# The first four tiles of a recurrent attention: outputs written in the projection's layout, half loads from two queues, later state updates

**Profile.** The page is one execution under the profiler, slowest core; times in us unless marked ns, Lnnn a source line. Parts: engine busy times, 40 slices in busy tenths (PEclk is TensorE's granted clock), DMA queues, the critical chain, the costliest instruction groups (busy, mean ns, idle before and its releaser), DMA issues.

```text
span 677.5 us, 14918 instructions
## 1 busy us (share of the span) xinstructions
PE 669.6 (99%) x5577; PEld 568.0 (84%) x5577; DVE 433.1 (64%) x764; ACT 279.3 (41%) x448; POOL 193.8 (29%) x179
## 2 busy tenths in 40 slices
PE   8989999999999999999999999999999999999998
PEld 6868888888888888888888888888899999999998
DVE  7598775454545555454644434467788888888873
ACT  3554444232333234233432234444445555555552
POOL 8663343043403342233303301000132333333310
PEclk9899999999999999999999999999999999999999
DMA  8535542133302440222203220130144444444431
GB/s 238 179 98 157 171 134 79 40 114 91 87 0 81 106 120 18 80 83 81 82 22 104 64 86 1 32 93 32 63 148 161 152 161 147 147 147 155 156 131 46
DMA packets 46345, 69.25 MB, mean 102 GB/s; under 512 B 4961, under 2 KB 35170, under 8 KB 46306
## 3 DMA queue, kind: packets, MB, share of 16 engines
q1 hardware_dynamic: 44448, 63.99, 30.8%
q10 hardware_dynamic: 1858, 4.72, 2.4%
HBM read 48.50 MB, written 20.19 MB: 101 GB/s over the span
## 4 chain that ended last, share of the span: by engine, by line
PE 95%; DVE 3%; issue 1%; DMA 0%; ACT 0%; ACTq 0%; DVEq 0%
PE ps L1052 18%; PE ps L1054 17%; PE ps L1053 17%; PE ps L1236 15%; PE ps L1280 10%; PE ps L1286 5%; PE ps L1047 2%; PE ps L1044 2%; PE ps L1043 2%; PE ps L1157 1%; PE ps L1088 1%; PE ps L1150 1%; PE ps L1077 1%; PE ps L1111 1%; PE ps L1067 1%
## 5 line engine op out<-in xcount | busy, mean ns | idle before, releaser
L883 DVE SCALAR_TENSOR_TENSOR ps<-ps,relus 128x512 f32<-128x512 f32 x96 | 67.0, 698 | 176.0 <-ACT relus L635 176.0
L635 ACT ACTIVATE relus<-ps 128x512 f32<-128x512 f32 x96 | 57.4, 598 | 240.4 <-PE ps L1054 232.2
L491 POOL TENSOR_TENSOR rkT<-rkT,decay 112x512 f32<-112x512 f32 x40 | 51.7, 1314 | 228.9 <-DMA rkT<-rk 228.8
L1052 PE MATMUL ps<-xT_hi,win_hi 128*128 128x512 f32 x270 | 105.0, 389 | 0.0
L1053 PE MATMUL ps<-xT_lo,win_hi 128*128 128x512 f32 x270 | 105.0, 389 | 0.0
L1054 PE MATMUL ps<-xT_hi,win_lo 128*128 128x512 f32 x270 | 105.0, 389 | 0.0
L1052 PE MATMUL ps<-g_hi,wout_hi 128*128 128x512 f32 x252 | 100.6, 399 | 2.0 <-DVE g_lo L887 2.0
L1054 PE MATMUL ps<-g_hi,wout_lo 128*128 128x512 f32 x252 | 98.2, 390 | 0.0
L1053 PE MATMUL ps<-g_lo,wout_hi 128*128 128x512 f32 x252 | 98.1, 389 | 0.0
L1236 PE MATMUL ps<-win_hi,xs 128*128 128x512 f32 x288 | 81.3, 391 | 0.0
L528 POOL TENSOR_TENSOR xs<-x2T,xs 128x384 fp32r<-128x384 f32 x24 | 24.4, 1018 | 165.4 <-ACT xs L680 165.4
(11 more groups left out here) (179 smaller groups left out, 1153.6 us busy)
## 6 DMA issues: line engine op xcount, KB each, us to landing
rkv<-tok SPq DMA_DIRECT2D x20, 576.0 KB, 5.0
ln_turned<-rkT SPq DMA_DIRECT2D x22, 512.0 KB, 2.6
rkT<-rk SPq DMA_DIRECT2D x44, 192.0 KB, 3.4
xT_hi<-ln_turned SPq DMA_DIRECT2D x44, 128.0 KB, 2.6
xT_lo<-ln_turned SPq DMA_DIRECT2D x44, 128.0 KB, 2.6
out<-rkv SPq DMA_DIRECT2D x24, 192.0 KB, 2.4
x_heads<-y_heads SPq DMA_DIRECT2D x40, 96.0 KB, 4.1
xT<-x_heads SPq DMA_DIRECT2D x20, 192.0 KB, 2.4
```

The costliest lines, as they stand in the source:

```text
L491: last = nc.gpsimd.tensor_tensor(mine, mine, decay[0:KR, a, :, HALF // 2:HALF // 2 + HALF].unsqueeze(2).to_broadcast([KR, PAIRS, 2, HALF]) ...
L635: nc.scalar.activation(relu, ps[:, HB0 + f % 2], ACT.Relu).then_inc(relu_done, 1)
L883: nc.vector.scalar_tensor_tensor(out=square, in0=square, scalar=0.0, in1=relu, op0=ALU.max, op1=ALU.mult).then_inc(square_done, 1)
L1052: nc.tensor.matmul(out_ap, w_hi, x_hi, start=first, stop=False)
```

**Starting point.**

| | before |
|---|---|
| time, median of 3 | 677.88 us (676.9 to 679.94) |
| the profiled execution's own time | 679.26 us |
| its span | 677.5 us |
| TensorE (PE) busy in the span | 669.6 us, 99% |
| VectorE (DVE) busy | 433.1 us, 64% |
| ScalarE (ACT) busy | 279.3 us, 41% |
| GpSimd (POOL) busy | 193.8 us, 29% |

**Reference program.**

```python
for t in range(S):                       # attention, per batch and head
    cur = np.einsum('bhd,bhe->bhde', u[None] * kt, vt)
    y[:, :, t] = np.einsum('bhd,bhde->bhe', rt, state + cur)
    state = w[None, :, :, None] * state + np.einsum('bhd,bhe->bhde', kt, vt)
...
x = y.transpose(0, 2, 1, 3).reshape(B * S, H * D)
h = np.maximum(x @ w_in, 0.0)            # first feed-forward, 384 -> 2048 -> 384
x = h * h @ w_out
h = x @ w_in                             # second, 384 -> 1024 -> 384
sm = softmax(h)
ln = layernorm(h * sm) * g_ln
out = ln @ w_out
```

**Change tried.** In the first four tiles, y is computed transposed: v in blocks of 32 columns is the stationary operand, the masked scores move, and the result lies in the bank that ScalarE and VectorE split into xT_hi and xT_lo. The copy of y and the transposes are gone. A block of 32 columns that has columns of two heads is made from a tile (`early_mixed`), zeroed by GpSimd and half filled by ScalarE, and a second matmul adds its other half. r and k of these tiles are loaded by halves, one from SyncE's queue and one from ScalarE's. The column of w is loaded first, by one half from each of these queues, ahead of u. The state updates of tiles 1 to 3 go behind the first hidden tile of block 0. One half of tile 2's diagonal goes from ScalarE to GpSimd. The sum and the diagonal of the fifth tile are made one step later. There are 12 warming matmuls at the start in place of 26, and 10 between the tiles in place of 11.

```diff
 EPS_SUM, EPS_VAR = 1e-9, 1e-6
-WARM_FIRST = 6
-WARM, WARM_WAIT, WARM_FIRST_OUTPUT = 26, 3, 5
...
@@ -168,7 +167,8 @@
                        xT_flat[:, 0:H * HB].rearrange("p (h n) -> p h n", n=HB)]
         state_mid, state_next = state_ahead[:, 0], state_ahead[:, 1]
         early_k_decay = state_ahead[:].rearrange("p a (q n) -> p (a q) n", n=D)
-        early_y = [xT_flat[:, 640 + n * DM:640 + (n + 1) * DM] for n in range(2)]
+        early_mixed = [xT_flat[:, 640 + n * PAIRS * BLOCK:640 + (n + 1) * PAIRS * BLOCK].rearrange("p (q n) -> p q n", n=BLOCK)
+                       for n in range(J)]
 
         halves = attn[:].rearrange("p h n -> p (h n)")[:, 0:H * HALF].rearrange("p (a q n) -> p a q n", a=2, q=PAIRS)
 
...
@@ -209,7 +209,11 @@
 
         def added_of(i, j):
 
-            return ps[:, (5, 6, 2, 4)[j], 0:PAIRS * D]
+            return ps[:, (6, 3, 7, 6)[j], 0:PAIRS * D]
+
+        def early_bank(j):
+
+            return (5, 1, 2, 4)[j]
 
         def added_by(chunk):
 
...
@@ -334,18 +339,20 @@
                 rows = tok[bass.ds(j, 1)].rearrange("a p n -> (a p) n")
                 sp.dma_start(rkv_of(j, j)[:, 2], rows[:, 2 * DM:]).then_inc(ld_v[j], 16)
 
+            sp.wait_ge(init_dve, 1)
+            sp.dma_start(w_col[HB:HB + D, 0, :], w_cols[1]).then_inc(ld_w, 16)
             load_rows(0, 0)
             sp.wait_ge(init_dve, 3)
-            load_rk(0, 0)
+            load_rk(0, 0, (0,))
             load_rows(1, 1)
             sp.wait_ge(pool_ready, 1)
-            load_rk(1, 1)
+            load_rk(1, 1, (0,))
             load_rows(2, 2)
             sp.wait_ge(pool_ready, 2)
+            load_rk(2, 2, (0,))
             load_v(0)
-            load_rk(2, 2)
             load_rows(3, 3)
-            load_rk(3, 3)
+            load_rk(3, 3, (0,))
             for j in range(1, J):
                 load_v(j)
             for n in range(RAW_SLOTS):
...
@@ -465,10 +472,12 @@
             def diagonal(j):
                 pool.wait_ge(ruk_summed, j + 1)
                 sums = ruk[:, j].rearrange("p (q a) -> p a q", a=2)
+                if j == 3:
+                    pool.wait_ge(early_y_done, 1)
                 for half in range(1):
                     nc.gpsimd.tensor_tensor(attn_of(j, j)[half], ident[:].unsqueeze(1).to_broadcast([P, PAIRS, C]),
                                             sums[:, half].unsqueeze(2).to_broadcast([P, PAIRS, C]), ALU.mult).then_inc(
-                                                diag_ready, 1)
+                                                diag_low_ready, 1)
 
             def decayed(i, j):
                 if early(i) and j == 0:
...
@@ -496,16 +505,16 @@
                 decayed(i, j)
                 products(i, j)
 
-            for j in range(J):
+            for j in range(3):
                 products(j, j)
+            nc.gpsimd.memset(xT_flat[:, 640:640 + J * PAIRS * BLOCK], 0.0).then_inc(mixed_zeroed, 1)
+            products(3, 3)
             decayed(0, 0)
-            pool.wait_ge(diag_ready, 2 * J - 2)
-            pool.wait_ge(early_y_done, 1)
+            diagonal(2)
             diagonal(3)
-            decayed(1, 1)
             pool.wait_ge(w1_hi_done, 1)
             nc.gpsimd.tensor_tensor(win_lo[:, 0:W1C], raw(0), f32(win_hi[:, 0:W1C]), ALU.subtract).then_inc(w1_lo_done, 1)
-            for j in range(2, J):
+            for j in range(1, J):
                 decayed(j, j)
             pool.wait_ge(early_y_done, J)
             nc.gpsimd.memset(halves, 0.0).then_inc(attn_zeroed, 1)
...
@@ -558,11 +567,14 @@
 
             act.sem_inc(g_hi_done, 1)
             act.sem_inc(x2_bank_free, KT)
-
+            act.sem_inc(y_copied, J)
+
+            act.wait_ge(init_dve, 1)
+            act.dma_start(w_col[0:D, 0, :], w_cols[0]).then_inc(ld_w, 16)
             act.dma_start(u_all[0:1], u_row.partition_broadcast(1)).then_inc(ld_u, 16)
-            act.wait_ge(init_dve, 2)
-            for half in range(2):
-                act.dma_start(w_col[half * HB:half * HB + D, 0, :], w_cols[half]).then_inc(ld_w, 16)
+            for j in range(J):
+                act.dma_start(rk_of(j, j)[HB:HB + D].rearrange("p a n -> p (a n)"),
+                              rk[j:j + 1, 1].rearrange("a d n -> (a d) n")).then_inc(ld_rk[j], 16)
             act.wait_ge(u_spread, 1)
             nc.scalar.activation(u_all[:], ps[:, 3, 0:DM], ACT.Copy).then_inc(u_ready, 1)
             act.wait_ge(init_dve, POWERS_DONE)
...
@@ -588,35 +600,38 @@
                     act.wait_ge(pool_ready, POOL_SETUP)
                 if j == 3:
                     act.wait_ge(early_y_done, 1)
-                for half in range(j // 3, 2):
+                for half in range(j // 2, 2):
                     for q in range(PAIRS):
                         h = 2 * q + half
                         last = nc.scalar.activation(attn_of(j, j)[half][:, q], ident[:], ACT.Identity,
                                                     scale=ruk[:, j, h:h + 1])
                     last.then_inc(diag_ready, 1)
 
-            def early_copy(j):
+            def mixed(j):
+                act.wait_ge(ld_v[j], 16)
+                if j == 0:
+                    act.wait_ge(mixed_zeroed, 1)
+                odd = rkv_of(j, j)[:, 2].rearrange("p (q n) -> p q n", n=2 * D)[:, :, D:D + BLOCK // 2]
+                nc.scalar.activation(early_mixed[j][:, :, BLOCK // 2:], odd, ACT.Copy).then_inc(mixed_ready, 1)
+
+            def early_hi(j):
                 act.wait_ge(early_y_done, j + 1)
-                nc.scalar.activation(early_y[j % 2], ps[:, banks_of(j, j)[0], 0:DM], ACT.Copy).then_inc(y_copied, 1)
-
-            def early_hi(j):
-                act.wait_ge(early_xT_done, j + 1)
                 nc.scalar.activation(xT_hi[:, :, j * C:(j + 1) * C],
-                                     ps[:, banks_of(j, j)[1], 0:DM].rearrange("p (k n) -> p k n", n=C),
+                                     ps[:, early_bank(j), 0:DM].rearrange("p (k n) -> p k n", n=C),
                                      ACT.Copy).then_inc(xT_hi_done, 1)
 
             diagonal(0)
             k_decays()
+            mixed(0)
             diagonal(1)
+            mixed(1)
             diagonal(2)
-            early_copy(0)
+            early_hi(0)
+            mixed(2)
             diagonal(3)
-            early_copy(1)
+            mixed(3)
             w1_hi(0)
-            early_hi(0)
-            early_copy(2)
             early_hi(1)
-            early_copy(3)
             early_hi(2)
             early_hi(3)
             w1_hi(1)
...
@@ -752,8 +767,8 @@
                 ins.then_inc(init_dve, 1)
                 dve.wait_ge(init_dve, count[0])
 
+            link(nc.vector.memset(w_col[:], 1.0))
             link(nc.vector.memset(relu[0:1, 0:P], 1.0))
-            link(nc.vector.memset(w_col[:], 1.0))
             link(nc.vector.memset(rkT[32:HB, 0], 0.0))
             link(nc.vector.memset(powers[:, :, 0:1], 1.0))
             dve.wait_ge(ld_w, 32)
...
@@ -792,12 +807,14 @@
             def mask(i, j):
 
                 dve.wait_ge(scores_done, i + 1)
-                if j == 3:
-                    dve.wait_ge(diag_ready, 2 * i + 2)
                 dve.sem_inc(mask_begun, 1)
                 for half in range(2):
-                    if j < 3:
-                        dve.wait_ge(diag_ready, 2 * i + 1 + half)
+                    if j < 2:
+                        dve.wait_ge(diag_ready, 2 * j + 1 + half)
+                    elif half:
+                        dve.wait_ge(diag_ready, j + 3)
+                    else:
+                        dve.wait_ge(diag_low_ready, j - 1)
                     nc.vector.copy_predicated(attn_of(i, j)[half],
                                               causal[:].bitcast(I32).unsqueeze(1).to_broadcast([P, PAIRS, C]),
                                               ps[:, banks_of(i, j)[half]].rearrange("p (q n) -> p q n", n=C)).then_inc(
...
@@ -826,8 +843,6 @@
             def attend(i, j):
                 mask_ahead(i, j)
                 middle_state(i, j)
-                sum_ruk(i, j)
-                diagonal(i, j)
 
             def update_state(i, j):
                 own = state[0:KR, j].rearrange("p (q n) -> p q n", n=D)
...
@@ -892,6 +907,9 @@
                         dve.wait_ge(attn_zeroed, 1)
                         dve.wait_ge(pool_ready, POOL_TABLES)
                         attend(J, 0)
+                    if attention and weights and f == 2:
+                        sum_ruk(J, 0)
+                        diagonal(J, 0)
                     if attention and f - 1 in SLOTS:
                         j = SLOTS.index(f - 1)
                         i = (g + 1) * J + j
...
@@ -1011,17 +1029,16 @@
             scale(3)
             sum_ruk(3, 3)
             mask(2, 2)
+            early_lo(0)
             mask(3, 3)
-            early_lo(0)
-            update_state(0, 0)
             early_lo(1)
             early_lo(2)
-            update_state(1, 1)
             early_lo(3)
```

(81 more changed lines are left out.)

**After the run.** New time over old: 1.0066, so slower.

| | before | after |
|---|---|---|
| median | 676.97 us (18 runs, 675.99 to 681.14) | 681.77 us (18 runs, 679.56 to 686.15) |
| ratio to before | | 1.0066 (95%: 1.0053 to 1.0080) |
| the profiled execution's own time | 679.26 us | 679.94 us |
| its span | 677.5 us | 678.2 us |

The change made the kernel slower by 0.66%, where a gain of 4.0 us was forecast and 677.5 us was the upper end of the range. The profiled execution of after is one of its quick ones, and that of before one of its slow ones; the causes are read from the traces, the sizes from the medians.

What follows compares the result with a forecast made beforehand. TensorE was taken to bound the opening until VectorE binds. Four tiles' 4.3 us and the decays' column's 0.4 us made 4.7; less 0.7 given back, 4.0 us, hence 673.9 us, range 670.5 to 677.5.

Steps and rivals of the forecast that it cites:

- The column of w: Opening: the decays' column, whose DMA takes 3.25 us on the chain, is issued roughly 0.4 us earlier.
- What is taken out of TensorE before that point should therefore come off, until VectorE binds.: Opening, before the first hidden matmul at 34.74 us: TensorE time removed shortens the kernel until VectorE binds; 4.3 us from four tiles.
- The outputs' price: First four tiles: new outputs take 16 matmuls, 32 records at 32 to 64 ns, 1.0 to 2.05 us, say 1.5.
- The transposes that go: First four tiles: three transposes per tile, 0.67 us, go; with outputs of about 1.9 us, 2.6 us together.
- the three updates that only moved: Behind the first hidden tile: updates of up to 0.81 us save no TensorE time but no longer delay that tile.
- What is given back: Opening: earlier first block meets GpSimd's preparation of the fifth tile, which does not come earlier by as much; 0.7 us off.
- The strongest way to the other side: Opening: GpSimd and VectorE collide, adding another 3.91 us wait, outputs reach only 64 ns a record; 679 us (slower: chance 0.11).

**Why the prediction was wrong.**

**The main cause.** The change lengthens TensorE's program ahead of the loop over blocks, by 37 matmul records and their weight loads, and in its new place the loop's unchanged body does not stay loaded from turn to turn. TensorE waits 2.06 and 2.01 us at the start of the second and third turns, with 18 loads of code of 16 KB between 180 and 330 us where the kernel before has none. Put into the kernel before alone, by 19 tiny matmuls that give the same count of records, the shift cost 4.0 us (681.17 against 677.16 us, ratio 1.0069, 1.0045 to 1.0093). With 40 such matmuls in the changed kernel, which move the loop further on, the waits and the loads were gone and the kernel took 675.8 us, 0.9974 of before (0.9961 to 0.9987), where the change as it stands is at 1.0066. The measured 681.77 us lie 7.9 us above the forecast of 673.9, and this is about half of it.

The Trainium skill's page "Advanced Engine Details and Errata" (ISA Cache) gives TensorE a cache of 128 KB for instructions, in lines of 16 KB or 256 instructions. The traces agree on the 16 KB (0.29 MB in 18 packets). By that page, an estimate: the loop's 544 matmuls (256 of plain float32 with two records each, every record with its weight load) and 95 other instructions make about 1,700, and touch 7 or 8 of the 8 lines, by where the first one falls. The section also says "Only 2 cache lines!", which does not fit TensorE here: in the kernel before this body runs from 180 to 330 us and no code of 16 KB is loaded. That the cache keeps 7 and not 8 is consistent with these runs, but no run here varies the place finely enough to show it.

**"What is taken out of TensorE before that point should therefore come off, until VectorE binds."** This step failed. By it, what is saved on TensorE ahead of the first hidden matmul comes off the whole time. The sum went over the opening alone and had no term for code that is only moved. At 52.59 us the changed kernel was ahead by 2.44 us; the waits at the two turns took 4.07 us. The condition in the step was met too, and GpSimd stood beside VectorE in it: TensorE waits 4.5 us in all for VectorE's scaled r and k ahead of the first hidden matmul, and 3.68 us for GpSimd behind it.

**The outputs' price lay at the lower end of its range.** They were put at 16 matmuls, 1.0 to 2.05 us a tile, 1.5 in the sum. The first tile's outputs run from 17.53 to 18.54 us, 1.0 us, so the sum had them 2.0 us too dear for four tiles. The transposes that go were put at 0.67 us a tile, read where the granted clock was low; at a clock of 1.00, in the kernel before with the 19 tiny matmuls, three of a tile take 0.35 to 0.49 us.

**The column of w was undersized.** Its earlier load was given 0.4 us. Its reciprocal starts at 2.77 us and not 5.26, and the first scores at 9.22 and not 13.06 us. But much of this ended in new waits: TensorE waits 2.37, 1.11 and 0.98 us for scaled r and k and 1.47 us for the mixed tile, which waits for its zeroing. The first hidden matmul is 6.63 us earlier in all. Of this, about 1.2 us are the three updates that only moved, which the prediction did not count as saved, and about 1.2 us belong to the low clock in the trace of before.

**What is given back was undersized: 0.7 us forecast, about 4.2 measured.** Of the 6.63 us, 2.44 are left at the second tile's outputs (52.59 against 55.03 us). TensorE waits 3.68 us for the keys of the fifth tile, since GpSimd's chain did not come earlier with it: its split of weights waits for ScalarE and starts at 25.44 us (25.93 before), and its keys are ready at 37.4 us (35.7 before), because one more tile's keys are now behind that split, and a copy and two multiplies took longer there (1.09, 1.72 and 1.71 us in place of 0.24, 1.0 and 1.0). The split and the fifth tile's keys after the change:

```profile
25.44 1.84 POOL L516 TENSOR_TENSOR win_lo<-x2T,win_hi 128x768 fp32r<-128x768 f32 x1 [1.15 <-ACT win_hi L565]
...
35.70 1.71 POOL L493 TENSOR_TENSOR k_dec<-rkv,k_decay 128x384 f32<-128x384 f32 x1
```

And before:

```profile
25.93 1.83 POOL L507 TENSOR_TENSOR win_lo<-x2T,win_hi 128x768 fp32r<-128x768 f32 x1 [2.04 <-ACT win_hi L556]
...
34.72 1.02 POOL L484 TENSOR_TENSOR k_dec<-rkv,k_decay 128x384 f32<-128x384 f32 x1
```

After this wait TensorE's granted clock is low, and nine matmuls take 3.76 us and not 2.18. With the place of the loop mended by the 40 matmuls, and so with these losses alone, the opening gains 1.8 us of the 4.0 forecast. Two traces that have the waits for code alike say nearly the same without the 40 matmuls. Against the kernel before with 19 tiny matmuls, whose clock is 1.00, the lead of the changed kernel is 5.42 us at the first hidden matmul (28.11 against 33.53 us), 1.27 us at the second turn with the wait taken off (183.70 against 184.97), and 1.3 us in the span (678.2 against 679.5). Loading r and k from one queue does not shorten the wait: it stayed at 3.68 us.

**The strongest way to the other side** was named as more collisions of GpSimd and VectorE. GpSimd's three longer operations each run while VectorE splits weights (28.80 to 30.03, 31.93 to 32.88 and 34.13 to 36.56 us); that this is what makes them longer is not shown. They did not decide the sign: with the place of the loop mended the kernel has the same 3.68 us wait and is faster than before.

**What stays open.** The shift alone costs 4.0 us and the mended opening gains 1.8 us, which sums to 2.2 us slower; the medians say 4.8. The profiled execution of the changed kernel is near the sum: its span of 678.2 us is 2.9 us above 675.3, the median span of the kernel before at a mean granted clock of 1.0. That clock was reached in 17 of the 24 executions of the kernel before beside the experiments, which span 674.2 to 675.8 us; six at 0.995 to 0.997 span 677.3 to 680.6 us (the last, at 0.999, 675.1). The 18 executions of the changed kernel lie at 0.990 to 0.997, never at 1.0. So the remaining 2 to 3 us go with a lower clock; why it is lower no run isolates. The shift and the mended opening were measured in another session than the 4.8 us. With the 40 matmuls two of eleven executions were at 1.0, with spans of 671.7 and 672.3 us, about 3 us under the kernel before at that clock. At the full clock, then, the mended opening may be worth most of the 4.0 us forecast; two executions, picked out afterwards, do not show it.

**What to carry to other kernels.**

A large loop body, here about 1,700 instructions by the estimate above, may have a price that depends on where it starts: when the instructions ahead of it change, look at its first instruction in each turn, and at the code queue, before anything is said of the change itself. Give a change to the prologue a term for moving the loop on the engine that sets the end; it can go either way, as here a longer program still, with 40 tiny matmuls, had no waits. And an earlier start of the engine that binds is worth only what its next supplier follows: here GpSimd's chain was held to 25 us by ScalarE's part of the weights, and 3.68 of the 6.63 us went into waiting for it.

**What the runs showed of the hardware.**

- Where the loop's body was loaded anew, TensorE waited 1.84 to 2.21 us at the start of a turn, in six cases in three programs; 17 or 18 loads of 16 KB came within 150 us. In the five programs with one such load or none in the same time the waits were absent.
- A semaphore increment on TensorE is not free: 60 of them delayed the next matmul from 4.25 to 10.70 us, 0.107 us each. Forty float32 matmuls of 32 columns by 8, which move the loop as far as 160 increments, took 2.7 us. They delayed the first scores by 2.1 us (11.30 against 9.22), but not the first hidden matmul (27.61 against 28.11).
- After 3.68 us without a matmul the granted clock fell: the window of 38 to 43 us of the changed kernel, below, has 0.66, and matmuls of 512 columns start 0.43 us apart (39.05, 39.48) and not 0.23 (42.30, 42.53 right behind it), near the ratio of the two levels, 1.2 and 2.4 GHz. A wait is not the only occasion: in the trace of before the clock was 0.66 from 30 to 35 us, where TensorE had been busy throughout the 5 us ahead.

```profile
38.00:43.00 5.00, 5.00 (x56) 4.02 (x48) 4.80 (x6) 0.00 (x0) 4.92 (x5) 0.66 0.05 19
```
